# Experts' first product by seven half-size block products, in windows of 1024 tokens by two relu tiles

**Trace summary.** One profiled execution on the slowest core, in us unless ns is written; L12 is line 12 of the kernel. 1 busy time (PEld: TensorE's weight loads), 2 busy tenths in 40 slices (PEclk: granted clock), 3 DMA queues, 4 the chain that ended last, 5 costly groups with the idle time before them and its releaser, 6 DMA issues.

```text
span 1875.4 us, 20899 instructions
## 1 busy us (share of the span) xinstructions
PE 1855.6 (99%) x8409; PEld 1533.4 (82%) x8409; DVE 615.5 (33%) x1013; ACT 413.1 (22%) x750; POOL 59.9 (3%) x58
## 2 busy tenths in 40 slices
PE   7999999999999999999999999999999999999999
PEld 5888888888888888888888888888888888888887
DVE  6656665621452113211321232123211321142121
ACT  6434344421121112111211121112111211121111
POOL 4200000310000000000000000000000000000000
PEclk9899999999999999999999999999999999999999
DMA  6101101110020002000200020002000200010001
GB/s 230 45 1 45 45 0 51 46 40 1 0 63 29 0 1 63 29 1 0 69 22 1 0 73 18 1 0 74 18 1 0 74 18 1 0 46 23 1 28 45
DMA packets 28231, 56.41 MB, mean 30 GB/s; under 512 B 5104, under 2 KB 5104, under 8 KB 27248
## 3 DMA queue, kind: packets, MB, share of 16 engines
q1 hardware_dynamic: 28144, 55.08, 9.2%
HBM read 50.61 MB, written 4.46 MB: 29 GB/s over the span
## 4 chain that ended last, share of the span: by engine, by line
PE 97%; DVE 1%; issue 1%; ACT 1%; POOL 0%; DVEq 0%; ACTq 0%; POOLq 0%
PE bank L1128 12%; PE bank L1130 12%; PE bank L1129 12%; PE bank L1142 12%; PE bank L1143 12%; PE bank L1144 12%; PE bank L1097 3%; PE bank L1098 3%; PE bank L1099 3%; PE bank L1081 1%; PE bank L1083 1%; PE bank L1082 1%; PE bank L1037 1%; PE bank L1070 1%; PE bank L1173 1%
## 5 line engine op out<-in xcount | busy, mean ns | idle before, releaser
L763 DVE SCALAR_TENSOR_TENSOR hl<-bank,hh 128x512 fp32r<-128x512 f32 x256 | 177.1, 692 | 952.8 <-ACT hh L538 952.8
L1128 PE MATMUL bank<-xh,w1h 128*128 128x512 f32 x1024 | 400.4, 391 | 0.2
L538 ACT ACTIVATE hh<-bank 128x512 fp32r<-128x512 f32 x256 | 153.1, 598 | 1116.2 <-PE bank L1130 1116.2
L1130 PE MATMUL bank<-xh,w1l 128*128 128x512 f32 x1024 | 398.7, 389 | 0.0
L1142 PE MATMUL bank<-w2h,hh 128*128 128x512 f32 x1024 | 398.5, 389 | 0.0
L1129 PE MATMUL bank<-xl,w1h 128*128 128x512 f32 x1024 | 398.5, 389 | 0.0
L1144 PE MATMUL bank<-w2h,hl 128*128 128x512 f32 x1024 | 398.4, 389 | 0.0
L1143 PE MATMUL bank<-w2l,hh 128*128 128x512 f32 x1024 | 398.3, 389 | 0.0
L1128 PEld LDWEIGHTS bank<-xh,w1h 128*128 128x128 f32 x1024 | 192.3, 188 | 40.8 <-issue 1.3
L1130 PEld LDWEIGHTS bank<-xh,w1l 128*128 128x128 f32 x1024 | 192.2, 188 | 40.3
L1142 PEld LDWEIGHTS bank<-w2h,hh 128*128 128x128 f32 x1024 | 192.2, 188 | 40.0
(11 more groups left out here) (129 smaller groups left out, 1372.0 us busy)
## 6 DMA issues: line engine op xcount, KB each, us to landing
st<-w SPq DMA_DIRECT2D x160, 256.0 KB, 2.7
xT<-xT SPq DMA_DIRECT2D x8, 512.0 KB, 8.0
xn<-xn SPq DMA_DIRECT2D x4, 1024.0 KB, 6.0
out<-yacc SPq DMA_DIRECT2D x3, 1024.0 KB, 3.9
out<-yacc SPq DMA_DIRECT2D x5, 256.0 KB, 2.1
sT<-sT SPq DMA_DIRECT2D x2, 128.0 KB, 3.3
wg_raw<-wg SPq DMA_DIRECT2D x1, 16.0 KB, 2.4
```

Of the source, the lines that this page charges most:

```text
L538: nc.scalar.activation(hh[:, f % NH], hpsum[f % NH][:], ACT.Relu).then_inc(s_hh, 1)
L763: v.scalar_tensor_tensor(hl[:, f % NH], hpsum[f % NH][:], 0.0, hh[:, f % NH].bitcast(f32), ALU.max, ALU.subtract).then_inc(s_hs, 1)
L1128: mm(out, w1h[:, f, k, :], xh[:, k, own_rows(c)], start=(k == 0), stop=False)
L1130: last = mm(out, w1l[:, f, k, :], xh[:, k, own_rows(c)], start=False, stop=(k == KT - 1))
```

**Old kernel.**

| | before |
|---|---|
| median of the runs | 1877.06 us |
| span of the profiled execution | 1875.4 us |
| that execution's TensorE matmuls busy | 1855.6 us (99%), 8409 of them |
| VectorE busy | 615.5 us (33%) |
| ScalarE busy | 413.1 us (22%) |
| GpSimd busy | 59.9 us (3%) |
| chain that ended last | TensorE 97%, VectorE 1%, issue 1%, ScalarE 1% |
| read from and written to HBM | 50.61 MB, 4.46 MB |

**Reference program.**

```python
h = x @ w_in; x = (h - tanh(h)) @ w_out              # 512 -> 2048 -> 512
logits = x @ w_gate; P = exp(logits - logits.max())  # 2304 x 8
for _ in range(8):
    P /= P.sum(1, keepdims=True) + 1e-09
    P /= P.sum(0, keepdims=True) + 1e-09
    P *= N / E
for e in range(8):                                   # 512 -> 1024 -> 512
    out += P[:, e:e + 1] * (np.maximum(x @ w1[e], 0.0) @ w2[e])
```

**Patch.** The first product of an expert is now taken in windows of 1024 tokens (two chunks) by 256 hidden units (two relu tiles). With x cut into 2 x 2 blocks and w1 into 2 x 2 blocks of 256 by 128, the four blocks of the hidden tile come from seven block products and sums of blocks in place of eight block products. The sums of w1's blocks are made on GpSimd in every window; those of x once for each half of the tokens. All experts are done for the first 1024 tokens, then all for the second, so that weights are loaded, summed and split twice. A window's sums of products are taken by VectorE out of PSUM. The second product follows one window behind, one token tile (six matmuls) after each block product, in two alternating banks; VectorE adds every window's outputs to `yacc`. State rows go along in the windows of the first half.

```diff
-            def up(b, c, f):
-                out = hpsum[f % NH][:]
-                for k in range(KT):
-                    mm(out, w1h[:, f, k, :], xh[:, k, own_rows(c)], start=(k == 0), stop=False)
-                    mm(out, w1h[:, f, k, :], xl[:, k, own_rows(c)], start=False, stop=False)
-                    last = mm(out, w1l[:, f, k, :], xh[:, k, own_rows(c)], start=False, stop=(k == KT - 1))
+            def product(e, g, which, out, first):
+                r, w = g % 2, W_OF[which]
+                for k in range(2):
+                    ...
+                    mm(out[:], wh, hi, start=(first and k == 0), stop=False, skip_group_check=not first)
+                    mm(out[:], wh, lo, start=False, stop=False, skip_group_check=not first)
+                    last = mm(out[:], wl, hi, start=False, stop=(k == 1), skip_group_check=not first)
+                last.then_inc(s_p, 1)
+            def output(m, g, t):
+                r, out, at = g % 2, yps[t % 2], slice(t * P, (t + 1) * P)
+                pe.wait_ge(s_ew2, m + 1)
+                pe.wait_ge(s_lo, 4 * m + (3 if t < ST else 4))
+                if not isinstance(m, int) or m or t >= 2:
+                    pe.wait_ge(s_yf, TT * m + t - 1)
+                for j in range(2):
+                    mm(out[:], he[:, r, 0, j, at], e2w[r][:, 0, j], start=(j == 0), stop=False)
+                    mm(out[:], he[:, r, 0, j, at], e2w[r][:, 1, j], start=False, stop=False)
+                    last = mm(out[:], he[:, r, 1, j, at], e2w[r][:, 0, j], start=False, stop=(j == 1))
+                last.then_inc(s_y, 1)
+            def state_up(e, g):          # 256 columns each, in every window of the first half
+                for k in range(KT):
+                    ...
+                    mm(out, xsh[:, k, :], wh, start=(k == 0), stop=False)
+                    mm(out, xsh[:, k, :], wl, start=False, stop=False)
+                    last = mm(out, xsl[:, k, :], wh, start=False, stop=(k == KT - 1))
+            def logits(c):               # fp32, 8 columns
+                for t in range(c * ST, c * ST + ST if c < C else TQ):
+                    for k in range(KT):
+                        ...
+                        last = mm(lgpsum[:, t * E:(t + 1) * E], tile, wg[:, k, :], start=(k == 0), stop=(k == KT - 1))
+            def window(e, g, states, before=True, after_states=None, ready=None):   # TensorE
+                ...
+                product(e, g, P1, a, True);   y(0)
+                product(e, g, P6, b, True);   y(1); state_up(e, g)
+                product(e, g, P5, up_c, True); y(2)
+                product(e, g, P7, up_d, True); y(3); state_turn(e, g)
+                pe.wait_ge(s_q, n + 1)
+                product(e, g, P2, a, False);  y(4)
+                pe.wait_ge(s_u, n + 1)
+                product(e, g, P3, up_c, False); y(5)
+                pe.wait_ge(s_c22, n + 1)
+                product(e, g, P4, up_d, False); y(6); state_output(n - 1, g - 1); y(7)
+            def window(...):             # VectorE, without waits and state rows
+                y(0); v.tensor_tensor(q, other[:], q, ALU.add)
+                y(1); v.tensor_tensor(c22, up_c[:], q, ALU.add)
+                y(2); v.tensor_tensor(c22, up_d[:], c22, ALU.add)
+                y(3); relu_lo(1, 1, 1)
+                y(4); relu_lo(0, 0, 2)
+                y(5); v.tensor_tensor(c12, up_c[:], q, ALU.add); v.tensor_tensor(c21, up_d[:], q, ALU.add)
+                y(6); relu_lo(0, 1, 3)
+                y(7); relu_lo(1, 0, 4)
+            def w1_sums(e, g):           # GpSimd: 512, 512 and 256 elements a partition
+                minus(raw_w1(r, WT1, WT2), raw_w1(r, W12, WT1), raw_w1(r, W11, W22)).then_inc(s_e1t, 1)
+                minus(raw_w1(r, WT2, WT4), raw_w1(r, W22, WT1), raw_w1(r, WT1, WT3)).then_inc(s_e1t, 1)
+                minus(raw_w1(r, WT4, WT4 + 1), raw_w1(r, W21, W11), raw_w1(r, WT2, WT4)).then_inc(s_e1t, 1)
+            def w1_lo_of(e, g, part):    # GpSimd: 1024 elements, twice in a window
+                minus(e1w[r][:, 1, b:b + 4], raw_w1(r, b, b + 4), e1w[r][:, 0, b:b + 4].bitcast(f32))
+            def w2_lo_of(e, g):          # GpSimd: 1024 elements
+                minus(e2w[r][:, 1], raw_w2(r), e2w[r][:, 0].bitcast(f32)).then_inc(s_ew2, 1)
+            def x_lo(half, which):       # GpSimd: 1024 elements, 7 times before the first window
+                minus(xs[:, which, 1], block_of_x(half, which), xs[:, which, 0].bitcast(f32))
```

More of the change, by code:

```diff
@@ L47, with build @@
 M_LAG = G - KT
[L48 to L54, removed]
+PAIRS = F // 2
+HALVES = 2
+WA = E * PAIRS
+W = HALVES * WA
+TT = 2 * ST
+STATE_T = TT
+NP = 7
+P1, P6, P5, P7, P2, P3, P4 = range(NP)
+X11, XS2, XS1, XS3, X12, XS4, X22 = range(NP)
+W21, W11, W12, W22, WT1, WT3, WT2, WT4 = range(8)
+W_OF = (W11, WT2, WT1, WT3, W21, W22, WT4)
+MAX_STEP = (0, 2)
+FIRST_ROUND = 5
+def build(nc, xT_d, xn_d, sT_d, w1_d, w2_d, e1_d, e2_d, wg_d, out_d):
     f32 = mybir.dt.float32
@@ new lines, in share @@
+        def share(at, end):
+            assert place[0] <= end, (place[0], end)
+            place[0] = at
+        at = place[0]
+        w1h = sb("w1h", [P, HF, KT, P], f32r)
+        w1l = sb("w1l", [P, HF, KT, P], f32r)
+        end = place[0]
+        share(at, end)
+        e1_odd = sb_split("experts_w1_odd", [P, 2, 8, 2 * P])
+        share(end, end)
+        at = place[0]
+        w2h = sb("w2h", [P, HF, DM], f32r)
+        w2l = sb("w2l", [P, HF, DM], f32r)
+        end = place[0]
+        share(at, end)
@@ new lines, in build @@
+        hs_f = sb("state_hidden", [P, 2 * P])
+        hsT = sb("state_hidden_T", [P, 2, 2, 2, P], f32r)
+        share(end, end)
+        e1_even = sb_split("experts_w1_even", [P, 2, 8, 2 * P])
+        at = place[0]
+        e2_odd = sb_split("experts_w2_odd", [P, 2, 2, DM])
+        end = place[0]
+        e2_even = sb_split("experts_w2_even", [P, 2, 2, DM])
+        end_e2 = place[0]
+        share(at, end_e2)
+        th = sb("tanh_h", [P, S])
+        x_st = sb("state_tokens", [P, KT, SB])
@@ new lines, in build @@
+        h_st = sb("state_tokens_hidden", [P, NH, SB])
+        share(end_e2, end)
+        at = place[0]
+        xq = sb("xq", [P, C, 2, KT, S], f32r)
+        end = place[0]
+        share(at, end)
+        xs_whole, xs = sb_split("token_blocks", [P, NP, 2, 2 * S])
+        q_u = sb("sum_of_first_two", [P, 2, S])
+        s4_b = sb("fourth_sum_b", [P, 2 * S])
+        share(end, end)
+        shared = place[0]
+        acc = sb("acc", [P, KT * T])
+        after_acc = place[0]
+        share(shared, after_acc)
@@ L102, in build @@
         hl = sb("hl", [P, NH, S], f32r)
[L103 to L110, removed]
-        end = place[0]
[L114 to L140, removed]
+        g_h = sb("h_less_tanh", [P, 2, S])
+        end = place[0]
+        share(at, end)
+        he_whole, he = sb_split("experts_hidden", [P, 2, 2, 2, 2 * S])
+        share(hiddens, end)
         sT = sb("sT", [P, B // 2, KT, P])
@@ L149, in build @@
         r1 = sb("r1", [P, 2, 4 * ST])
-        assert place[0] <= scratch
-        place[0] = end
+        share(end, end)
+        at = place[0]
+        sTh = sb("sTh", [P, B // 2, KT, P], f32r)
+        sTl = sb("sTl", [P, B // 2, KT, P], f32r)
+        end = place[0]
+        share(at, end)
+        sums = sb("first_and_third_sum", [P, 2, 2 * S])
+        share(end, end)
+        xsh = sb("state_rows_hi", [P, KT, SB], f32r)
+        xsl = sb("state_rows_lo", [P, KT, SB], f32r)
         ident = sb("ident", [P, P])
         pr = sb("pr", [P, E, TQ])
+        wg = sb("wg", [P, KT, E])
         gcur = sb("gate_now", [P, TQ])
@@ L176, in build @@
         sr_ps = bank[5]
+        up_ab = (bank[7], bank[6])
+        up_c, up_d = bank[4], bank[5]
+        lgpsum = bank[0]
+        sypsum = bank[0]
+        stpsum = bank[1]
+        yps = bank[2:4]
         def sem(name):
@@ L304, in load_x, with load_w1, load_w2 @@
                 sp.dma_start(xn[:, b % 2], xn_d[b]).then_inc(s_xn[b % 2], 16)
[L306 to L321, removed]
+            def load_w1(hb, s):
+                sp.dma_start(st1[:, s], w1_d[hb, s]).then_inc(s_w1in[s], 16)
+            def load_w2(hb, s):
+                sp.dma_start(st2[:, s], w2_d[hb, s]).then_inc(s_w2in[s], 16)
             load_xT_group(0, 0)
@@ L360, in _ @@
[L360 to L380, removed]
+                    load_w2(hb + 1, s)
+            def load_e1(x, g):
+                sp.dma_start(raw_w1(g % 2, W21, WT1), e1_d[x, g]).then_inc(s_e1in[g % 2], 16)
@@ new lines, in expert, with store_A @@
+            def expert(e, x):
+                for g in range(PAIRS):
+                    next_e1(e, g, x if g < 2 else x + 1)
+                    if isinstance(e, int) and e == 0 and g == 0:
+                        sp.wait_ge(s_p, 1)
+                        load_e2(0, 1)
+                    else:
+                        next_e2(e, g, x if g < 3 else x + 1)
+            def store_A(t):
```

(178 more changed lines are left out.)

782 lines of the change are left out of this document (441 added, 341 removed).

**Predicted.** TensorE was taken to bound the expert stage. From 1877 us: less 87 for matmuls saved, plus 4 for state rows, 5 for logits, 5 for first-window waits and 2 at the change of halves, giving 1806 us, range 1791 to 1835.

**Outcome.** New time over old: 0.9974, so close to no change.

The kernel takes 1871.69 us after the change (median of 20 runs, 1865.67 to 1878.73) and 1876.89 us before (20 runs, 1874.86 to 1877.96): the ratio is 0.9974, 95% interval 0.9965 to 0.9983. That is 5 us faster where 71 us were predicted. The first page lines of the kernel after say that work moved as meant: fewer matmuls, VectorE from 33% to 58%, GpSimd from 3% to 40%. Each line is one engine's busy time, or the busy tenths of 40 slices of the span.

What follows compares the result with a forecast made beforehand.

Steps and rivals of the forecast that it cites:

- the saving on TensorE: Expert stage, 64 windows: seven block products of six matmuls replace eight, so 384 matmuls of 0.227 us go, 87 us less.
- the step that let all added work fit beside TensorE: Expert windows: work moved to the other engines should fit into 84 to 90 matmuls, about 20 us.
- The work of VectorE: Each expert window: eight output additions, five sums and four relu remainders, 12.5 us, some 14 with the state rows.
- the state rows' 256-column matmuls: State rows' first product: 384 matmuls of 256 columns replace 192 of 512, 48 us at 0.125 each where 44 were.
- GpSimd's load: Each expert window: 4352 elements per partition at 1.425 us per 512, 12 us.
- the logits: Gate logits on TensorE: 68 tiny fp32 matmuls at 0.11 to 0.25 us each, some 5 us more than about 9.
- waits at the first window's token blocks: First expert window: token blocks need some seven 1024-element GpSimd subtractions, 5 us added for waits.
- the change of halves: Where the token halves change: 2 us added for waits.
- The rival named: GpSimd takes twice as long an element beside busier VectorE; 24 us sets every window, about 1925 us; slower outcome overall 0.05.

**Why the prediction was wrong.**

The change was forecast to bring 1877 us down to 1806, and the kernel measured 1871.7. The direction and the saving on TensorE were right. What failed is the step that let all added work fit beside TensorE: GpSimd's.

**The saving is real.** Seven block products in place of eight, in each of 64 windows (1024 tokens by 256 hidden units), take 384 matmuls of 0.227 us, 87 us, off TensorE. In the 1276 us from 600 us on TensorE waits for 1.1 us, at full clock, and with one product of six matmuls added to each of the 64 windows the kernel took 79 us more. The work of VectorE, reckoned at 14 us a window, and of GpSimd, at 12 us, does fit into such a steady window of 20.4 to 23.5 us: an output addition measured 0.75 us, a 1024-element subtraction 2.46 us, and the state rows' 256-column matmuls start 0.12 us apart where 0.125 was estimated.

**The main cause of the loss: GpSimd changes between two kinds of work.** The step that failed took GpSimd's load as the sum of the elements of its subtractions, 12 us a window, and put nothing for the rest. The kernel also has eight gate rounds, each with a sum over the partitions of a small tile, a reduction that GpSimd makes, and the change puts them between its subtractions of weights. Each change from tensor_tensor to the reduction showed 5.7 to 6.8 us of idle time for which the profile names no cause, each change back 6.8 to 7.5 us: some 14 us around a reduction of 0.43 us. From 420 to 572 us that is 105 us of GpSimd's time in 152. The two windows with three reductions each took 51 us where TensorE's work is 23.5 us; the weights came late, TensorE stood still for up to 17.2 us at a time and ran on at the lower clock after it (0.79 granted from 481 to 513 us). With the eight reductions replaced by a tensor_tensor in the same places, under the same waits, the kernel took 1812.05 us: 59.6 of the 65.7 us that the prediction missed. Eight tiny tensor_tensors put between the reductions of the kernel before, where GpSimd had nothing else to do, cost 49.5 us. The Trainium skill, in its page "GPSIMD Engine Reference", section "Instruction dispatch", says that the first call to a freshly loaded GpSimd kernel pays a load of about 6 us with no visible profile instruction. The idle time before a reduction, 5.7 to 6.8 us, is of that size; the traces add that the way back costs as much and more, and that it is paid at every change. That a load is what fills it is shown by no run here.

**The second term that was too small: the logits.** They were priced at 14 us, 5 over the old form, by their own passes. The passes do come to 15 us at full clock (136 of 0.111 us each), but the granted clock was at half (1.2 GHz) for most of the first window of the profiled execution, which took 40.5 us. With the same number of matmuls over 128 columns in place of 8, the clock stayed at full (2.4 GHz), the window took 26.5 us and the kernel 8 us less by the medians. In the profiles of three other versions with the same first window it took 31.2 to 37.6 us, so the fall differs from execution to execution. The Trainium skill, in "TensorE: Matmul & The Clock Gate", part 1, says that the throttled state is the default and that activity releases it. The trace agrees in so far as the clock was back at 1.00 from 413 to 460 us, where 512-column products followed each other; it fell in the groups of 8-column products with TensorE never idle.

**What was priced too high.** 5 us for waits at the first window's token blocks and 2 us for the change of halves: TensorE has no wait in the first window, and 1.1 us after 600 us. That gives about 6 us back. The account is then 1806 + 60 for the changes, + 1 for the logits' passes, + 8 to 10 for the clock in the first window, - 6: 1869 to 1871 us, against 1871.7. It adds the results of separate runs; no run took out both causes without adding waits of its own.

**The rival named was near and wrong.** It had GpSimd too slow as the way to a slower kernel, but by a longer time for each element beside a busy VectorE, in every window. GpSimd's subtractions did not slow down (2.46 us for 1024 elements, where 512 took 1.425 before); it was late in four windows, for a cost that no element count shows. The trace of before shows the eight reductions in a row on a GpSimd with nothing else to do. It gives no price for a change of kind, since the one change there lies within 70.6 us of waiting for VectorE; but it does show that the change would put them among other work. Their place, and not their 0.4 us, was what the change altered.

**What to carry to other kernels.**

Where work moves to GpSimd, list its instructions in order and count the changes between kinds, 6 to 7.5 us each here, before adding up elements; a reduction over the partitions that was free in a row of its own can cost 14 us beside tensor work. A sum over the partitions of a small tile can be made as a matmul with ones: that alone, into a bank that VectorE alone reads, took the changed kernel from 1871.7 to 1817.7 us. Where a stage of TensorE has thin matmuls, price it at half clock as well, its longer matmuls too, and profile it more than once: the same first window took 31 to 40 us. Judge a set-up stage by itself: 1.4 us saved in each of 64 windows was nearly lost in the first six.

**What the runs showed of the hardware.**

- GpSimd went idle for 5.7 to 6.8 us before a reduction over the partitions that followed a tensor_tensor, and for 6.8 to 7.5 us before a tensor_tensor that followed a reduction (kernel after); over all runs the two were 5.7 to 7.2 and 6.7 to 9.3 us, even where the tensor_tensor was 0.19 us long. Reductions that followed each other, and subtractions that followed each other, did not show it.
- Half of the eight reductions cost 11.5 us, all of them 59.6 us.
- An fp32 pass of 128 columns and one of 8 columns both started 0.111 us apart at full clock. With the first the granted clock stayed at full; with the second, in the same places, it fell to half for a part of the first window that differed between executions (window of 26.5 us against 31.2 to 40.5).
- With two or three token tiles of 8-column products at a time, in place of four, the first window took 28.0 us in one profile and 35.2 us in another; the median of the runs was the same.
- A relu remainder on VectorE took 0.68 us in most cases, with its first input in PSUM or in SBUF (medians 0.680 and 0.682 from 1200 to 1800 us of the kernel after). Single ones with both inputs in SBUF took up to 2.63 us, which brings their mean to 0.846 us; why was not tried, and it was off the path that sets the end.
